# Front part of a fused attention and two-layer kernel: small tiles of the array, and a weight product moved among the softmax steps

### Which function is being tuned?

```python
# B, H, S, Ns, D = 8, 8, 512, 32, 64; all float32
scores = scale * np.matmul(x, state.transpose(0, 1, 3, 2))      # 512 rows x 32 states, per head
a = softmax(scores)                                             # over the states
xread = np.matmul(a, state)
scores2 = scale * np.matmul(state, x.transpose(0, 1, 3, 2))     # the same scores, turned
a2 = softmax(scores2)                                           # over the 512 rows
sread = np.matmul(a2, x)
z = concatenate([xread, sread], axis=2)  ->  4352 rows x 512
h = (z @ w1) * (z @ w2) @ w3                                    # 512 -> 1024 -> 1024
y = h @ w_out                                                   # -> 512
g = y @ w_in2; out = (g - np.tanh(g)) @ w_out2                  # 512 -> 2048 -> 512
```

### What does the change do?

Scores are now computed turned (32 states x 512 rows), in tiles of 64 rows by 32 columns of the array. V is computed in 32 units; a unit is two matmuls for each pass, each with 64 rows of the array (one head) and 128 columns (four entries), into two banks. The read of the states uses tiles of 128 rows by 32 columns, and its result is turned once more (`sread_turn`). The product of w3 and w_out is cut in 32 pieces (`piece`) of six matmuls, which stand among the steps of entries 0 to 5; 12 of the units stand behind the entries, 8 of them in the loop of the first layer for the states' rows. x has one buffer in each layout. The quarters of w1 and w2 after the second are loaded once the product is done, since they take its place. V is stored by four DMAs per unit, of 32 partitions each. The parts of the diff spoken of:

```diff
@@ -71,6 +71,12 @@
 PASSES = ((0, 0), (0, 1), (1, 0))
 LAST = len(PASSES) - 1
 VRING = 4
+RING = 4
+UNITS = Q * 2 * 4
+FIRST = (0, 0, 2, 4, 6, 9, 12, 16, 20)
+LATE = 5
+EARLY = 7
 class Map:
@@ -98,7 +104,7 @@
...
+    def load_xT(eng, e, parts=((0, Q),)):
+        after(eng, scored, e)
+        for lo, hi in parts:
+            eng.dma_start(xT[:, lo:hi, :], x_cols[e, :, lo:hi, :]).then_inc(xT_in, 16)
     def load_xs(eng, e):
-        after(eng, sread_done, e - 1)
-        eng.dma_start(xs[e % 2][:, :, :], x_rows[e]).then_inc(xs_in[e % 2], 16)
+        after(eng, sread_done, e)
+        eng.dma_start(xs[:, :, :], x_rows[e]).then_inc(xs_in, 16)
...
+            for k in range(2):
+                sp.wait_ge(emptied[k], turn_of["v", v] + 1)
+            q, i, c = of_unit(v)
+            for u in range(4):
+                sp.dma_start(v_dram[4 * i + u, q * NS:(q + 1) * NS, :, c // 2, c % 2 * W:(c % 2 + 1) * W],
+                             vs[u * NS:(u + 1) * NS, v % RING, :, :]).then_inc(v_out[v % RING], 16)
...
+            cols = slice(u * F1, (u + 1) * F1)
+            act.wait_ge(w_in[k][u], 16)
+            act.activation(w12[0][k][:, cols], w_raw[k][:, cols], ACT.Copy).then_inc(w_hi, 1)
+        def unit(v):
+            act.wait_ge(filled[0], turn_of["v", v] + 1)
+            after(act, v_out[v % RING], 64 * (v // RING))
+            act.activation(vs[:, v % RING, 0, :], pair("v", v)[0], ACT.Copy).then_inc(emptied[0], 1)
+        def copy_st(e):
+            act.wait_ge(scored, e + 1)
+            after(act, st_turned, e)
+            after(act, tok_max, e)
+            act.activation(stS[:, :, :], px[:, :].rearrange("p (g s) -> p g s", g=G), ACT.Copy).then_inc(st_copied, 1)
...
+        for e in range(1, LATE + 1):
+            v, p = FIRST[e], first_piece(e)
+            copy_st(e)
+            piece(p)
+            exp_a2(e)
+            unit(v)
+            piece(p + 1)
+            turn_a(e - 1)
+            piece(p + 2)
+            unit(v + 1)
+            piece(p + 3)
+            turn_a2_half(e)
+            exp_a(e)
+            piece(p + 4)
+            copy_sr(e)
+            if v + 2 < FIRST[e + 1]:
+                unit(v + 2)
+            if e in (2, 3):
+                split_w(1, e - 2)
+            if e in (1, 3, 5):
+                split_s((e + 1) // 2)
+        for e in range(LATE + 1, B):
             v = FIRST[e]
-            if e == 0:
...
+        for e in range(1, LATE + 1):
+            v, p = FIRST[e], first_piece(e)
+            tokens_max(e)
+            copy_srT(e - 1)
+            piece(p)
+            unit(v)
+            rows_max(e)
+            tokens_scale(e)
+            piece(p + 1)
+            rows_sub(e)
+            piece(p + 2)
+            unit(v + 1)
+            piece(p + 3)
+            turn_a2_half(e)
+            rows_sum(e)
+            piece(p + 4)
+            if e in (2, 3):
+                split_w(1, e - 2)
+            rows_invert(e)
+            if v + 2 < FIRST[e + 1]:
+                unit(v + 2)
+            if e in (1, 3, 5):
+                split_s((e + 1) // 2)
+        for e in range(LATE + 1, B):
...
     def tensor(pe):
         def scores(e):
-            i, par = e // 2, e % 2
-            if par == 0:
-                pe.wait_ge(sT_in[i], 16)
-            pe.wait_ge(xT_in[par], 16 * (i + 1))
-            after(pe, sc_copied, e)
-            for j in range(J):
-                for q in range(Q):
-                    at = j * H * NS + q * 2 * NS
-                    mm = pe.matmul(ps[:, at:at + 2 * NS], xT[par][:, q, j * P:(j + 1) * P],
-                                   sT[:, i, q, par * 64:par * 64 + 64], start=True, stop=True)
+            if e == 0:
+                pe.wait_ge(sT_in, 16)
+            pe.wait_ge(xT_in, 64 + 16 * e)
+            after(pe, tok_exp, 2 * e)
+            after(pe, st_copied, e)
+            for q in range(Q):
+                for g in range(G):
+                    rows = slice(g * D, (g + 1) * D)
+                    mm = pe.matmul(px[q * NS:(q + 1) * NS, g * W:(g + 1) * W], sT[rows, e, q, :], xT[rows, q, :], start=True, stop=True)
             mm.then_inc(scored, 1)
         def scores_turn(e):
             if e == 0:
                 pe.wait_ge(ident_ready, 1)
-            pe.wait_ge(sc_copied, e + 1)
-            after(pe, sread_copied, 2 * e)
+            pe.wait_ge(st_copied, e + 1)
+            after(pe, row_sub, e)
+            after(pe, srT_copied, e)
             for g in range(G):
                 for j in range(J):
-                    mm = pe.transpose(px[:, g * W + j * P:g * W + (j + 1) * P], sc[:, j * H + 4 * g:j * H + 4 * g + 4, :], ident[:, :])
-            mm.then_inc(scT_done, 1)
+                    at = j * G * P + g * P
+                    mm = pe.transpose(ps[:, at:at + P], stS[:, g, j * P:(j + 1) * P], ident[:, :])
+            mm.then_inc(st_turned, 1)
+        def room(kind, n, k):
+            key = earlier[kind, n]
+            if key is None:
+                if banks_of[kind, n] == "z":
+                    pe.wait_ge(prod_lo, NF1)
+            elif key[0] == "a":
+                pe.wait_ge(aT_out, 2 * key[1] + k + 1)
+            else:
+                pe.wait_ge(emptied[k], turn_of[key] + 1)
         def a2_turn(e):
             pe.wait_ge(a2_ready, 2 * e + 2)
             for g in range(G):
-                after(pe, emptied[g], turn_a2(e))
+                room("a2", e, g)
                 for j in range(J):
                     mm = pe.transpose(pt[g][:, j * P:(j + 1) * P], a2[:, g, j * P:(j + 1) * P], ident[:, :])
-                mm.then_inc(turned[g], 1)
+                mm.then_inc(filled[g], 1)
         def a_turn(e):
             pe.wait_ge(a_ready, e + 1)
             for g in range(G):
-                after(pe, emptied[g], turn_a(e))
+                room("a", e, g)
                 for j in range(J):
                     mm = pe.transpose(pt[g][:, j * P:(j + 1) * P], a[:, j * H + 4 * g:j * H + 4 * g + 4, :], ident[:, :])
-                mm.then_inc(turned[g], 1)
+            mm.then_inc(a_turned, 1)
         def sread(e):
-            par = e % 2
-            pe.wait_ge(xs_in[par], 16 * (e // 2 + 1))
+            pe.wait_ge(xs_in, 16 * (e + 1))
             for g in range(G):
-                pe.wait_ge(emptied[g], turn_a2(e) + 1)
-            pe.wait_ge(tok_exp, 2 * e + 2)
-            for q in range(Q):
+                pe.wait_ge(emptied[g], turn_of["a2", e] + 1)
+            pe.wait_ge(row_sub, e + 1)
+            for g in range(G):
                 for j in range(J):
-                    mm = pe.matmul(px[:, q * 64:q * 64 + 64], xs[par][:, j, q * P:(q + 1) * P],
-                                   a2T[:, q // 2, j, q % 2 * 64:q % 2 * 64 + 64], start=j == 0, stop=j == J - 1)
+                    for q in range(Q):
+                        at = q * P + g * D
+                        mm = pe.matmul(ps[q * NS:(q + 1) * NS, g * D:(g + 1) * D], a2T[:, g, j, q * NS:(q + 1) * NS],
+                                       xs[:, j, at:at + D], start=j == 0, stop=j == J - 1)
             mm.then_inc(sread_done, 1)
-        def chunk(v):
-            q, i, c = of_chunk(v)
-            if v % 8 == 0:
-                pe.wait_ge(sTc_lo, v // 8 + 1)
+        def sread_turn(e):
+            pe.wait_ge(sr_copied, e + 1)
+            pe.transpose(ps[:, W:W + P], sr[:, :], ident[:, :]).then_inc(sr_turned, 1)
+        def piece(p):
+            r, n = p // 4, p % 4
+            if n == 0:
+                pe.wait_ge(w3_lo, r + 1)
+                after(pe, prod_lo, r - 1)
+            if r == 0:
+                pe.wait_ge(wo_lo, n + 1)
+            for k in (2 * n, 2 * n + 1):
+                for m, (s, t) in enumerate(PASSES):
+                    mm = pe.matmul(pz[r % 2], w3T[s][:, r % 2, k, :], wos[t][:, k, :],
+                                   start=k + m == 0, stop=k == NF1 - 1 and m == LAST)
+            if n == 3:
+                mm.then_inc(prod_done, 1)
+        def unit(v):
+            q, i, c = of_unit(v)
+            if c == 0:
+                pe.wait_ge(sV_lo, v // 4 + 1)
             if i == 0 and c % 2 == 0:
                 pe.wait_ge(w_lo, 2 * q + c // 2 + 1)
-            if v >= 2:
-                pe.wait_ge(v_copied[(v - 2) % RING], (v - 2) // RING + 1)
+            for k in range(2):
+                room("v", v, k)
             for m, (s, t) in enumerate(PASSES):
-                mm = pe.matmul(pv[v % 2], sTc[s][:, v // 8 % 2, i % 2, :], w12[t][:, q, c * W:(c + 1) * W],
-                               start=m == 0, stop=m == LAST)
-            mm.then_inc(v_done, 1)
-        def entry(e):
+                for h in range(2):
+                    rows = slice(h * D, (h + 1) * D)
+                    mm = pe.matmul(pair("v", v)[h], sV[s][rows, v // 4 % 2, :], w12[t][q][rows, c * W:(c + 1) * W],
+                                   start=m == 0, stop=m == LAST)
+                    if m == LAST:
+                        mm.then_inc(filled[h], 1)
+        scores(0)
```

(232 more changed lines are left out.)

490 lines of the change are left out of this document (212 added, 278 removed).

### What does the profiler show before the change?

How to read it: one execution, slowest core, us unless ns; L and a number is a source line. 1 busy time by engine, 2 the same in 40 slices (tenths; PEclk the granted TensorE clock), 3 DMA queues, 4 the chain that set the end, 5 groups by cost and what they waited for, 6 DMA issues and landing times. The chain is left out here.

```text
span 1324.7 us, 17076 instructions
## 1 busy us (share of the span) xinstructions
PE 1301.9 (98%) x6272; PEld 1092.3 (82%) x6272; DVE 808.1 (61%) x1345; ACT 575.5 (43%) x1070; POOL 16.4 (1%) x14
## 2 busy tenths in 40 slices
PE   7999999999999999999999999999999999999997
PEld 6988988888888888878888888888888888888886
DVE  4776534344444444367867667667676676676765
ACT  4555423334434433244544444444444344444443
POOL 0111000000000000000000000000000000000000
PEclk9999999999999999999999999999999999999999
DMA  8887232122323321121110100100101001000000
GB/s 339 306 281 281 80 112 88 48 83 93 112 72 103 103 95 48 47 80 48 48 48 17 48 1 16 48 7 11 48 16 48 0 16 48 8 16 32 8 32 17
DMA packets 58205, 97.76 MB, mean 74 GB/s; under 512 B 4128, under 2 KB 37920, under 8 KB 54048
## 3 DMA queue, kind: packets, MB, share of 16 engines
q1 hardware_dynamic: 53792, 87.83, 20.2%
q10 hardware_dynamic: 4352, 9.18, 2.0%
HBM read 62.39 MB, written 34.60 MB: 73 GB/s over the span
## 5 line engine op out<-in xcount | busy, mean ns | idle before, releaser
L1216 ACT ACTIVATE hq<-bank 128x512 f32<-128x512 f32 (+1 forms) x144 | 82.8, 575 | 399.0 <-PE bank L1319 398.9
L1319 PE MATMUL bank<-ysp_hi,wi_hi 128*128 128x512 f32 (+1 forms) x576 | 217.3, 377 | 0.7 <-DVE ysp_lo L1014 0.7
L1319 PE MATMUL bank<-ysp_hi,wi_lo 128*128 128x512 f32 (+1 forms) x576 | 217.2, 377 | 0.0
L1319 PE MATMUL bank<-ysp_lo,wi_hi 128*128 128x512 f32 (+1 forms) x576 | 217.2, 377 | 0.0
L1341 PE MATMUL wide<-wz_hi,gsp_hi 128*128 128x512 f32 x544 | 212.7, 391 | 4.2 <-DVE gsp_lo L1267 3.3
L1273 DVE TENSOR_TENSOR hw<-hw,hq 128x512 f32<-128x512 f32 (+1 forms) x144 | 95.5, 663 | 198.6 <-ACT hw L1221 195.0
L1341 PE MATMUL wide<-wz_lo,gsp_hi 128*128 128x512 f32 x544 | 211.8, 389 | 0.0
L1341 PE MATMUL wide<-wz_hi,gsp_lo 128*128 128x512 f32 x544 | 211.8, 389 | 0.0
L1319 PEld LDWEIGHTS bank<-ysp_hi,wi_hi 128*128 128x128 f32 x576 | 108.4, 188 | 21.6 <-DVE ysp_lo L1014 1.1
L1319 PEld LDWEIGHTS bank<-ysp_lo,wi_hi 128*128 128x128 f32 x576 | 108.2, 188 | 20.6
L1319 PEld LDWEIGHTS bank<-ysp_hi,wi_lo 128*128 128x128 f32 x576 | 108.3, 188 | 20.0
(11 more groups left out here) (121 smaller groups left out, 1959.4 us busy)
## 6 DMA issues: line engine op xcount, KB each, us to landing
v_dram<-vs SPq DMA_DIRECT2D x64, 256.0 KB, 6.3
vr<-v_dram SPq DMA_DIRECT2D x64, 256.0 KB, 3.0
xT<-in_x_cols SPq DMA_DIRECT2D x8, 1024.0 KB, 6.1
xs<-in_x_rows SPq DMA_DIRECT2D x8, 1024.0 KB, 8.2
y_dram<-ysb SPq DMA_DIRECT2D x8, 1024.0 KB, 4.3
yr<-y_dram SPq DMA_DIRECT2D x32, 256.0 KB, 3.5
out<-ysb SPq DMA_DIRECT2D x8, 1024.0 KB, 4.7
wraw<-in_moe_w_in ACTq DMA_DIRECT2D x16, 256.0 KB, 2.4
```

The lines of the kernel that those rows point to most:

```text
L1216: act.activation(hq[:, f % 2, 0:w], ph[f % 2][:, 0:w], ACT.Square).then_inc(sq_done, 1)
L1319: mm = pe.matmul(ph[f % 2][:, 0:w], wi[s][:, c, f * P:(f + 1) * P], ysp[k][u][c][:, 0:w], start=c + m == 0, stop=c == KC - 1 and m == LAST)
```

### What were the times without the change?

| | before |
|---|---|
| time, median of 3 runs | 1328.2 us (1326.63 to 1328.41) |
| profiled execution, its own time | 1327.22 us |
| profiled execution, span | 1324.7 us |
| granted TensorE clock, mean | 0.999 |
| TensorE busy | 1301.9 us, 98% of the span |
| VectorE busy | 808.1 us, 61% |
| ScalarE busy | 575.5 us, 43% |
| HBM read and written | 62.39 and 34.60 MB |

### Faster or slower?

Faster: a run takes 1.4% less time than it did.

The changed kernel takes 1308.63 us in the median of 4 runs (1306.28 to 1310.68), the kernel before beside it 1327.51 us (1326.63 to 1328.41). The ratio is 0.9857, with a 95% interval from 0.9838 to 0.9877: 18.9 us or 1.4% faster. Forecast were 1295 us and a range of 1277 to 1318 us. The profiled execution of the changed kernel took 1306.28 us, the shortest of its four; what the profiles give for gains of a few us is to be read with that in mind.

A forecast was written before the change was run, and what follows sets the result against it. The prediction took TensorE to bound the front part until the softmax chain or VectorE takes over. About 49 us gross, less 8, 6 and 3 given back, was taken as net minus 33: 1328 - 33 = 1295 us, range 1277 to 1318.

The forecast's parts named there:

- TensorE sets the time of the front part, until the chain takes over: Front part: TensorE, busy 38.53 of 40 us, sets the time; removing its work shortens the kernel until softmax chain or VectorE binds.
- V is halved, minus 22 us: V's 192 matmuls, about 44 us: pairs on different row halves run side by side, saving 22 us.
- The 6 us set aside for all changes of shape and the turn added: Front part: 6 us given back to draining between tile shapes and to the added turn.
- Scores minus 18 us, the read minus 9 us: Per entry, scores fall from about 3.6 to 1.3 us, the read of states from 3.6 to some 2.5 us.
- The product is moved, at the same price, and its pieces fill most of the chain: Product's 192 matmuls stay at 0.23 us each; pieces and units fill most of the 13 us chain in entries 1 to 5.
- 8 us for waits, 3 for a later start: Given back: 8 us to waits in the softmax chain, 3 us to a start waiting for w3 and w_out.
- The late entries are bound by VectorE's list: Entries 6 and 7: pieces and units fill less of the chain; VectorE's list is near 14.5 us.
- Without overlap of the tiles, 1355 us: Strongest slower case: V stays 44 us, scores take some 6 us an entry, waits remain; about 1355 us; chance of slower 0.10.
- 17 of 49 us: Whole front part: about 49 us gross gain; given back 8 us for waits, 6 for shapes and turn, 3 for the start.

### Why was the prediction right, with two of its terms far off?

The main cause of the gain is that small tiles of the array work at the same time, and that the product of w3 and w_out fills most of the holes this leaves. The new forms of V, the scores and the read take about 62 us off TensorE (22, 20 and 20); without overlap of tiles the kernel took 1380.5 us, 72 us more. What is left of the 62 is 18.9 us (1327.5 to 1308.6), since the front part is then bound in part by the chain of the softmax and by waits that only the order of work makes, no longer by TensorE alone.

- *TensorE sets the time of the front part, until the chain takes over:* right. Before, TensorE was busy 38.5 of 40 us there. With both matmuls of each V pair on the same half of the array, 22 us more for TensorE, the kernel took 1327.2 us, 18.6 us more, some 6 of them since more work ran at half clock; without overlap anywhere 81 us of TensorE time were added and 72 us showed. But 10 us added to the read alone cost only 3.4 to 5.7 us: where there are waits, a part of TensorE's time is absorbed.
- *V is halved, minus 22 us:* the halves run side by side as forecast, 0.24 us for a pair. But a unit costs 1.10 us among matmuls of another shape, not 0.69: 0.41 us for two changes of shape, 13 us for 32 units if all stand so. The 6 us set aside for all changes of shape and the turn added were the term mis-sized here.
- *Scores minus 18 us, the read minus 9 us:* from its start to that of the next group, scores came to 1.02 us an entry instead of 3.48, which is 20 us; the read to 1.03 instead of 3.59, which is 20 us and twice what was forecast. The estimate of 2.5 us for the read is what it takes without overlap of its four tiles (2.3 us, measured); the overlap brings the other 1.3 us, and that is the part that the forecast missed. The Trainium skill, page TensorEngine Tiling (Array Packing), section Theoretical Speedup, gives up to four times for a dimension of at most 32 and says in its section Key Properties that a change of tiling mode drains the engine. The trace agrees with the first in direction: the read's overlap is worth 2.3 times (2.34 to 1.03 us), with its new form 3.5 times. With the second it agrees in that two changes cost 0.41 us; the drain itself no run shows.
- *The product is moved, at the same price, and its pieces fill most of the chain:* its 192 matmuls keep their slot of 0.23 us at the full clock, but in these places they cost far less than that. With 25 of the 32 pieces taken out of the entries and done in one block, the kernel took 1347.5 us, 39 us more than the changed kernel and more than the kernel before. With 150 idle matmuls put where the pieces had been, it took 1338.65 us, 8.8 us less than with nothing there, and entries 2 to 5 took what they take in the changed kernel (14.4 to 16.8 us each). So, against empty places, the pieces ride free; part of that is the clock, 1.00 with them and 0.59 without. The tiles and the new order of steps without pieces among them lost against the kernel before, so the pieces decide the sign as much as the tiles do. The prediction had named the filling and given it no price. The tiles within the old order of steps were not tried.
- *8 us for waits, 3 for a later start:* far too little; this is the term that was furthest off. TensorE is idle 34.8 us up to 200 us, against 11.9 us up to 220 us before: 23 us more. Its largest new items are waits for the split states (10.6 us), for the copy of the read's turn (6.6 us) and for the split w_out at the start (4.9 us). The first two are order, the first in part: with the states split ahead of the weights and that copy ahead of the maximum on VectorE they fell to 5.4 us and to nothing, and the kernel took 1299.5 us, 9.1 us less.
- *The late entries are bound by VectorE's list:* open. With the states split first VectorE was busy 18.8 of 20 us there, but with 4.7 us of its list moved to GpSimd the kernel got no faster (1308.3 us against 1304.3 us, with intervals that overlap), with new waits and a lower clock in the same stretch.
- *Without overlap of the tiles, 1355 us:* the right side, too mild. With no overlap anywhere the kernel took 1380.5 us; scores took 7.1 us an entry, not 6, and V's changes of shape stayed.
- *Clock:* the prediction had left it out. The kernel before was at 1.00 throughout the front part, but for its first work up to 17.8 us; the changed one has spells of half clock behind its waits, with slots of 0.43 us, and 0.83 in the mean from 120 to 160 us. In the spells at 41 to 45, 120 to 123, 134 to 137 and 148 to 153 us, some 15 us of work at half speed, that is about 7 us lost by an estimate from these stretches. With 33 idle matmuls put into the late waits the clock stayed at 1.00 and the median was 3.7 us lower, with intervals that overlap. The Trainium skill, page TensorE: Matmul & The Clock Gate, section What's actually happening, names the same two levels, with the lower one for an engine that has been idle; the trace agrees (1.2 GHz right behind a wait of 4.56 us). In the kernel with the product in one block the clock was 0.59 in the mean with no wait longer than 2.0 us in those entries.

As a sum: 62 saved, less 23 of idle time, 13 of changes of shape and 7 of half clock, leaves 19 us, where the front part of the profiled execution became 22 us shorter (221.5 to 199.5). These 3 us are not accounted for; the kernel before paid for some changes of form as well. That 19 is also the measured gain is chance: of the 22 us, 1.9 are lost again to a new wait in the first large stage, and the profiled execution is 2.4 us faster than the median. The prediction's own terms give back 17 of 49 us, which leaves 32, not the 33 that it took; that changes nothing. It forecast 13 us too little gain, 11 of them at the read, and gave back some 26 us too little, in waits, changes of shape and clock. The two errors partly cancelled, which is luck: the time ended 13.6 us above the forecast and inside the range.

### What carries over to other kernels?

When a dense engine is relieved by tens of microseconds, ask first what work will fill the holes: here an independent product, spread in pieces of 1.4 us through a chain of dependent steps, cost nothing against leaving the holes empty, and without it the same tiles made the kernel slower than before. Then read every new wait for the order of the instructions that release it, before adding any resource. Group tile shapes together, since each change costs about 0.2 us here.

### What did the runs show of the hardware that was not expected?

- 64 matmul instructions of 128 rows by 32 columns with 64 columns of data take 1.03 us when they take turns among four column tiles, and 2.3 us tile by tile. Sixteen of 64 x 32 with 512 columns take 1.02 us over eight tiles; sixteen of 64 x 128 in a single row half take 7.06 us, 0.44 us each at a clock of 1.00, where V's matmuls on split operands take 0.23 us each.
- Idle matmuls can shorten a kernel: 150 more of them took 8.8 us off. TensorE stayed at 2.4 GHz (mean clock 1.00 against 0.59), and its short steps in the chain ran at nearly twice the speed (scores 1.09 us instead of 1.96).
- Busying TensorE ahead of the first work raised the clock for the first scores only; after waits of 1.3 and 2.7 us it was at half again, and the time changed by no more than its uncertainty.
- GpSimd needs 4.7 us for two 128x1024 subtractions that VectorE does in 2.4 us.
- The same kernel, run eight times, took 1304.8 us at a mean clock of 0.994 and 1310.2 us at 0.987 as the ends of one set of four; single runs differ by more than the 3 to 4 us of several gains here.
